# Moving the network's first up step and group 0's rows ahead, on one core

### What is the reference?

```python
# experts: rows of expert e
h = np.maximum(x[mask] @ w1[e], 0.0)
out[mask] = gate_w[mask, None] * eom[mask, e, None] * (h @ w2[e])
# network
h = x @ w_in
g = np.where(h >= 1, h, np.where(h <= -1, 0.0, (h + 1) ** 2 / 4.0))
return (g @ w_out).astype(np.float32)
```

### Which lines change?

The first up step, up(0, 0), moves from behind the last item into it, between its item_ht and its output. For that the activation of step 0 moves too: on DVE (split_gelu(0)) ahead of the last add_item, on ACT ahead of the wait for the last y_added. Group 0's blocks of rows move from the last two items (2, 3 and then 0, 1) to the third last and second last (0, 1 and then 2, 3), in each item one before the hidden layer of the next and one behind it. They all use bank 7 now, each waits for the low part of the one before, and the up steps use banks 4 and 7 where they used 4 and 5; the later groups' rows use banks 5 and 6. g_t is placed ahead of y_t1 in memory. The wait for all stores moves from POOL's end to SP's.

```diff
+UP_BANKS = (4, 7)
-ROWS_BANKS = ((7, 4), (6, 7), (6, 7))
-ROWS_BESIDE = ((2, 3), (0, 1))
+ROWS_BANKS = ((7, 7), (5, 6), (5, 6))
...
 # SP, at its end
+            for u in range(2):
+                sp.wait_ge(stored[u], 16 * NT // 2)
 # POOL, at its end
-            for u in range(2):
-                pool.wait_ge(stored[u], 16 * NT // 2)
 # ACT, item
                 evac_ht(i, first)
+                if ahead == 2:
+                    act.wait_ge(x_copied, ITEMS - 1)
+                    evac_rows(0, 0)
+                if ahead == 1:
+                    evac_rows(0, 2)
                 if ahead >= 1:
                     relu(i + 1, False)
-                if ahead < 2:
-                    act.wait_ge(x_copied, ITEMS - 1)
-                    for n in ROWS_BESIDE[ahead]:
-                        evac_rows(0, n)
                 if ahead >= 2:
                     evac_xt(i + 2, u)
+                if ahead == 2:
+                    evac_rows(0, 1)
+                if ahead == 1:
+                    evac_rows(0, 3)
 # ACT, the network
-            act.wait_ge(y_added, ITEMS)
...
                     square_and_high(g * FC2 + f)
+                    if g == 0 and f == 0:
+                        act.wait_ge(y_added, ITEMS)
 # DVE, item
                 evac_ht(i)
+                if ahead in (1, 2):
+                    low_rows(0, 4 - 2 * ahead)
                 if ahead >= 2:
                     evac_xt(i + 2, u, k + 1)
+                if ahead == 2:
+                    low_rows(0, 1)
+                if ahead == 1:
+                    low_rows(0, 3)
+                if ahead == 0:
+                    split_gelu(0)
                 if not first:
                     dve.wait_ge(y_added, i)
-                if ahead < 2:
-                    for n in ROWS_BESIDE[ahead]:
-                        low_rows(0, n)
                 add_item(i, u)
 # PE, group_rows
-                if m >= 2:
+                if m == KC:
+                    pe.wait_ge(y_added, ITEMS)
+                if g == 0 and m >= 1:
+                    pe.wait_ge(ytl_done, m)
+                elif g > 0:
                     pe.wait_ge(ytl_done, m - 1)
 # PE, item
                 item_ht(i, first)
+                if ahead in (1, 2):
+                    group_rows(0, 4 - 2 * ahead)
                 if ahead >= 1:
                     hidden(i + 1, 1 - u, False)
                 if ahead >= 2:
                     item_xt(i + 2, u, k + 1, False)
-                if ahead < 2:
-                    for n in ROWS_BESIDE[ahead]:
-                        group_rows(0, n)
+                if ahead in (1, 2):
+                    group_rows(0, 5 - 2 * ahead)
+                if ahead == 0:
+                    pe.wait_ge(w_ready, CPU * (E + 1))
+                    up(0, 0)
                 output(i, u, unit_base(i, 1), isinstance(i, int) and i < 2)
 # PE, up
-                if n == 1:
-                    pe.wait_ge(y_added, ITEMS)
 # PE, ahead of the network's loop
-            pe.wait_ge(w_ready, CPU * (E + 1))
-            up(0, 0)
```

More of the change, by code:

```diff
@@ L207, in build @@
     ffn = [late]
+    g_t = place("g_t", [P, 2, 2, BANK], F32R, ffn)
     y_ts = [place("y_t0", [P, 2, KC, GROUP * P], F32R, rows_at), place("y_t1", [P, 2, KC, GROUP * P], F32R, ffn)]
-    g_t = place("g_t", [P, 2, 2, BANK], F32R, ffn)
     g_a = place("g_a", [P, 2, BANK], F32, rows_at)
@@ L753, in _ @@
                 item(i, i % 2, i // 2, False, ITEMS - 1 - i)
-            act.wait_ge(y_added, ITEMS)
             def square_and_high(n):
                 act.wait_ge(over_done, 2 * (n + 1))
-                act.activation(ps[:, 4 + n % 2, :], g_a[:, n % 2, :], ACT.Square, bias=half[:], scale=0.5)\
+                act.activation(ps[:, UP_BANKS[n % 2], :], g_a[:, n % 2, :], ACT.Square, bias=half[:], scale=0.5)\
                     .then_inc(sq_done, 1)
@@ L766, in square_and_high @@
                     act.wait_ge(f2_done, n - 1 - (n - 2) // FC2)
-                act.activation(g_t[:, n % 2, 0, :], ps[:, 4 + n % 2, :], ACT.Copy).then_inc(gh_done, 1)
+                act.activation(g_t[:, n % 2, 0, :], ps[:, UP_BANKS[n % 2], :], ACT.Copy).then_inc(gh_done, 1)
             def outputs(g):
@@ L1088, in low_rows, with split_gelu @@
                                   ALU.subtract).then_inc(ytl_done, 1)
+            def split_gelu(n):
+                h_ps = ps[:, UP_BANKS[n % 2], :]
+                dve.wait_ge(f_done, n + 1)
+                if n >= 2:
+                    dve.wait_ge(gl_done, n - 1)
+                dve.tensor_scalar(g_a[:, n % 2, :], h_ps, -1.0, 1.0, ALU.max, ALU.min).then_inc(over_done, 1)
+                dve.tensor_scalar(g_b[:, n % 2, :], h_ps, -1.0, 0.0, ALU.add, ALU.max).then_inc(over_done, 1)
+                dve.wait_ge(over_done, 2 * (n + 1))
+                dve.wait_ge(sq_done, n + 1)
+                dve.tensor_tensor(h_ps, h_ps, g_b[:, n % 2, :], ALU.add).then_inc(g_done, 1)
+                dve.wait_ge(gh_done, n + 1)
+                dve.tensor_tensor(g_t[:, n % 2, 1, :], h_ps, g_t[:, n % 2, 0, :].bitcast(F32),
+                                  ALU.subtract).then_inc(gl_done, 1)
             def item(i, u, k, first, ahead):
                 evac_ht(i)
+                if ahead in (1, 2):
+                    low_rows(0, 4 - 2 * ahead)
                 if ahead >= 2:
                     evac_xt(i + 2, u, k + 1)
+                if ahead == 2:
[4 more added lines that the diff above has]
+                    split_gelu(0)
                 if not first:
                     dve.wait_ge(y_added, i)
-                if ahead < 2:
-                    for n in ROWS_BESIDE[ahead]:
-                        low_rows(0, n)
                 add_item(i, u)
@@ L1121, in _ @@
                 for f in range(FC2):
[L1123 to L1135, removed]
+                    if g > 0 or f > 0:
+                        split_gelu(g * FC2 + f)
                     if f in ROWS_AT and g + 1 < GROUPS:
@@ L1422, in output, with up @@
                 last.then_inc(item_done, 1)
+            wi = weights[:, 0].rearrange("p a (k f) -> p a k f", k=KC)
+            def up(g, f):
+                n = g * FC2 + f
+                if f == 0:
+                    pe.wait_ge(ytl_done, (g + 1) * KC)
+                if n >= 2:
+                    pe.wait_ge(gl_done, n - 1)
+                for k in range(KC):
+                    for j, (a, b) in enumerate(((0, 0), (0, 1), (1, 0))):
+                        last = mm(ps[:, UP_BANKS[n % 2], :], wi[:, a, k, f * P:(f + 1) * P], y_ts[g % 2][:, b, k, :],
+                                  start=(k == 0 and j == 0), stop=(k == KC - 1 and j == 2))
+                last.then_inc(f_done, 1)
             def item(i, u, k, first, ahead):
                 item_ht(i, first)
+                if ahead in (1, 2):
+                    group_rows(0, 4 - 2 * ahead)
                 if ahead >= 1:
@@ L1444, in _ @@
                 item(i, i % 2, i // 2, False, ITEMS - 1 - i)
-            wi = weights[:, 0].rearrange("p a (k f) -> p a k f", k=KC)
             wo = weights[:, 1].rearrange("p a (k f) -> p a k f", k=FC2)
[L1450 to L1453, removed]
-                if n == 1:
-                    pe.wait_ge(y_added, ITEMS)
[L1456 to L1462, removed]
             def down(g, f, tiles=range(GROUP)):
```

### Where does the old version spend its time?

One profiled execution on the slowest core, in us unless ns is written; L12 is line 12 of the kernel. 1 busy time (PEld: TensorE's weight loads), 2 busy tenths in 40 slices (PEclk: granted clock), 3 DMA queues, 4 the chain that ended last, 5 costly groups with the idle time before them and its releaser, 6 DMA issues.

```text
span 848.1 us, 13736 instructions
## 1 busy us (share of the span) xinstructions
PE 806.5 (95%) x4370; PEld 677.9 (80%) x4371; DVE 434.6 (51%) x765; ACT 398.1 (47%) x787; POOL 348.4 (41%) x343
## 2 busy tenths in 40 slices
PE   7999999999999966999999999999999999999994
PEld 4788888888888845888888888877888888888883
DVE  4777777777777885222212212235445444554542
ACT  4888888888888836332222223222223322332222
POOL 6335554355542107878857857774000100010001
PEclk9999999999999987999999999999999999999998
DMA  4334423323210227599959859674000100010001
GB/s 107 107 113 153 112 96 96 105 75 99 77 46 19 75 95 261 210 329 353 309 198 320 274 198 348 247 257 139 2 1 1 49 1 1 0 50 1 1 0 50
DMA packets 45428, 105.43 MB, mean 124 GB/s; under 512 B 5200, under 2 KB 12880, under 8 KB 44368
## 3 DMA queue, kind: packets, MB, share of 16 engines
q1 hardware_dynamic: 29584, 60.92, 22.2%
q0 software_dynamic: 15808, 44.04, 15.6%
HBM read 92.37 MB, written 6.29 MB: 116 GB/s over the span
## 4 chain that ended last, share of the span: by engine, by line
PE 83%; ACT 8%; issue 5%; DVE 3%; POOL 1%; ACTq 0%; DVEq 0%; POOLq 0%
PE ps L1473 15%; PE ps L1460 15%; PE ps L1420 12%; PE ps L1400 12%; PE ps L1227 6%; PE ps L1213 3%; PE ps L1243 3%; PE ps L1214 3%; PE ps L1241 3%; ACT qk_t L592 2%; PE ps L1168 2%; PE ps L1410 2%; ACT prob L603 2%; ACT p_t L629 2%; PE ps L1255 2%
## 5 line engine op out<-in xcount | busy, mean ns | idle before, releaser
L394 POOL TENSOR_TENSOR weights<-raw_w,weights 128x2048 fp32r<-128x2048 f32 x34 | 157.2, 4626 | 49.6 <-DMA weights<-in_moe_w 35.0
L1473 PE MATMUL ps<-weights,g_t 128*128 128x512 f32 x576 | 141.2, 394 | 2.5 <-DVE g_t L1134 2.5
L1460 PE MATMUL ps<-y_t,weights 128*128 128x512 f32 x576 | 139.3, 391 | 0.0
L1473 PEld LDWEIGHTS ps<-weights,g_t 128*128 128x128 f32 x576 | 107.3, 188 | 27.3 <-DVE g_t L1134 4.2
L1460 PEld LDWEIGHTS ps<-y_t,weights 128*128 128x128 f32 x576 | 108.1, 188 | 23.8
L907 DVE TENSOR_TENSOR p_t<-ps,p_t 128x384 fp32r<-128x384 f32 x192 | 99.1, 552 | 44.2 <-ACT p_t L629 42.5
L1400 PE MATMUL ps<-weights,x_t 128*128 x456 | 111.2, 400 | 1.7 <-DVE x_t L1067 1.7
L1420 PE MATMUL ps<-weights,h_t 128*128 x456 | 109.4, 396 | 1.7 <-issue 1.7
L565 POOL DMA_INDIRECT out<-y_sb,order_u x12 | 11.8, 979 | 240.7 <-ACT y_sb L776 238.9
L760 ACT ACTIVATE ps<-g_a,half 128x512 f32<-128x512 f32 x48 | 33.4, 695 | 149.1 <-DVE g_b L1129 149.1
L1400 PEld LDWEIGHTS ps<-weights,x_t 128*128 128x128 f32 x456 | 85.3, 191 | 20.1 <-issue 2.3
(11 more groups left out here) (176 smaller groups left out, 1073.9 us busy)
## 6 DMA issues: line engine op xcount, KB each, us to landing
raw_w<-in_moe_w SPq DMA_DIRECT2D x32, 1024.0 KB, 5.9
weights<-in_moe_w POOLq DMA_DIRECT2D x28, 1024.0 KB, 9.2
qk_t<-qk_t SPq DMA_DIRECT2D x32, 192.0 KB, 2.6
raw_w<-in_moe_w_in SPq DMA_DIRECT2D x4, 1024.0 KB, 6.0
weights<-in_moe_w_in POOLq DMA_DIRECT2D x4, 1024.0 KB, 8.5
raw_w<-in_moe_w_out SPq DMA_DIRECT2D x4, 1024.0 KB, 7.7
weights<-in_moe_w_out POOLq DMA_DIRECT2D x4, 1024.0 KB, 12.3
raw<-in_q SPq DMA_DIRECT2D x16, 192.0 KB, 3.2
```

Of the source, the lines that this page charges most:

```text
L394: pool.tensor_tensor(weights[:, unit % 2, 1, c * CHUNK:(c + 1) * CHUNK], low_chunk(unit, c), high_chunk(unit, c).bitcast(F32), ALU.subtrac ...
L1460: last = mm(ps[:, 4 + n % 2, :], wi[:, a, k, f * P:(f + 1) * P], y_ts[g % 2][:, b, k, :], start=(k == 0 and j == 0), stop=(k == KC - 1 and ...
L1473: last = mm(ps[:, t, :], g_t[:, n % 2, a, t * P:(t + 1) * P], wo[:, b, f, :], start=(f == 0 and j == 0), stop=(f == FC2 - 1 and j == 2))
```

### What were the times without the change?

| | |
|---|---|
| time of the profiled execution | 850.05 us |
| its span | 848.1 us |
| PE busy | 806.5 us (95%) |
| DVE, ACT, POOL busy | 434.6, 398.1, 348.4 us |
| chain that ended last: PE, ACT, issue, DVE, POOL | 83%, 8%, 5%, 3%, 1% |
| PE busy from 580 to 840 us | 257.40 of 260 us, granted clock 1.00 |
| last issue of a store ends | 841.29 us |

### What did the forecast say?

The prediction took PE to bound the kernel at the seam, idle there twice. Its sum was 850.8 - 3.4 (gaps) + 0.3 (w_in stall) - 0.2 (SP wait) = 847.5 us, range 846.1 to 849.0.

### Faster or slower?

The kernel now needs 0.59% less time.

The changed kernel took 845.36 us (median of 4 runs, 844.65 to 846.72), the kernel before 850.64 us (the median of four, with one execution more than in the first section): a ratio of 0.9941, with a 95% interval of 0.9929 to 0.9953. The gain is 5.3 us by the medians (4.0 to 6.0 us by the interval), where 3.3 us was predicted. A second measurement gave 844.78 against 850.44 us, 0.9934 (0.9920 to 0.9947).

A forecast was written before the change was run, and what follows sets the result against it.

The forecast's parts named there:

- The missed step: Program end: moving the wait for the stores to SP touches only the tail behind the last store, saving 0.2 us.
- The two gaps at the seam: PE's waits before the last item's outputs (1.72 us) and first down step (1.69 us) both go, saving 3.4 us.
- The stall on w_in: Before up(0, 0): PE would wait for w_in's last split, which ends at 558.04, costing 0.3 us.
- w_out's first split: Before the first down step: moves some 1.5 us later, ending about 568.8, with 2 us to spare.
- the strongest way to "not faster": Before the first down step: w_out's first chunk lands another 6 us later, the step loses 3.9 us, time 851.4 us.

### Why the prediction had the direction and the gaps, but 2 us too little

The change took 5.3 us off (850.64 to 845.36; 5.7 in a second measurement), where 3.3 was forecast. It comes from two places that add up: PE's two waits between the expert layer and the network (the seam) are filled, which is worth 3.8 us by itself, and the tail behind the last store is 2.0 us shorter. The prediction priced the first nearly right and missed the second.

**The missed step: moving the wait for the stores was called worth 0.2 us, and it is worth 2.0.** The argument was that it touches only what stands behind the last store. It does, but the tail was 6.81 us long, and that was not asked about. With 2.0 in the place of 0.2 the forecast's own sum gives 845.7 us. POOL issued the last store, waited 1.8 us for it to land, and then ran a closing drain of 4.56 us. With the wait on SP the landing passes under the drain, which begins to count at POOL's last issue. The old kernel with only this wait moved took 848.18 instead of 850.13 us; the new one with the wait left on POOL took 846.30 us. When POOL waited for the second last store only, it was held 0.5 us and the end came 0.6 us later behind its last issue. With one store fewer on POOL the last issue came 1.5 us earlier in the trace and the kernel took 1.6 us less, though by the intervals of the times alone that is not quite clear. In the seven traces in which POOL waits for no store, the span ends 4.8 us behind its last issue; in the two in which it waits for all, 6.8. All of this follows from "the end is POOL's last issue, or its last wait if that is later, plus 4.6 us and the little that closes the program". The clue was in the trace of the kernel before: 6.8 us without any busy engine behind the last row of POOL, and the transfer behind the last store over by about 843.

**The two gaps at the seam: right in kind, a little small.** The prediction had PE idle for 1.72 us before the last item's outputs and 1.69 us before the first down step, and had up(0, 0) fill the first while the activation hides under the outputs. Both gaps are gone: h_t is ready 0.6 us before the outputs start and g_t 3.8 us before the down step. The net sum was 3.1 us, 3.4 less 0.3 for a stall. The trace gives 3.52 us from the third last item's transposes to the first down step, and the changed kernel with the wait left on POOL took 846.30 us, 3.8 less than the old one's 850.13 beside it (3.1 to 5.4 by the interval, which holds the forecast too). What the trace has above the forecast, 0.4 us, is explained by how idle time was read. A row's idle time counts from the end of the row before, and a matmul row's end lies behind the point where the next one could have started: eight transposes are drawn 1.04 us long, but in an unbroken stream the next work starts 0.79 to 0.88 us after they start. So the gap of 1.72 us takes about 0.2 us more than that from the stream. With the second gap it is the same: twelve up products are drawn 2.88 us long and the next work starts 2.72 us after they start, so 1.69 us is about 0.16 us short. By the Trainium skill (Perfetto Trace Analysis, Tensor Engine Instruction (MATMUL, LD_WEIGHTS)) the end of a TensorE instruction in a profile is estimated and not observed; the rows here, which overlap the next group by 0.15 to 0.25 us wherever PE is busy, agree.

**The stall on w_in: right.** The prediction had PE wait 0.3 us for w_in's last split (made by POOL) before up(0, 0). Measured, it was about 0.2 us: the last split of w_in ended at 560.87 and up(0, 0) started at 560.93. With both last blocks of rows behind the hidden layer, the split was done 0.23 us before up(0, 0) and the stall was gone. w_out's first split, forecast at 568.8 with 2 us to spare, came at 570.38 with 1.7 us to spare in an execution that ran 1.5 us late. So the strongest way to "not faster", a first chunk of w_out that lands another 6 us later, did not occur.

**What the rows' new place does.** The early up step and the spread rows give their gain only together. With the up step early but the rows in the last two items, PE waited 2.79 us for the rows' low parts; the kernel took 848.60 us, 0.4 us more than the tail alone gives. With the rows spread but the up step late, the gap before the outputs grew to 2.59 us, and the kernel took 850.58 us, the time of the old kernel although the tail's 2 us were in it. In both the gap was paid twice, by the idle time and by a granted clock of 0.50 behind it. The new banks and g_t's new place were not varied by themselves, so no run shows whether they are worth anything of their own.

### What carries over to other kernels?

Read what stands behind the last store as a chain of its own: which engine ends last, what it waits for, and what it still has to do after that wait. Here POOL had a closing drain of 4.6 us, so the final wait belongs on another engine, and POOL's last issue is to come as early as it can. Work that is to fill a gap must have its own inputs ready before the gap: moving up(0, 0) together with the rows was worth 3.8 us, and moving it without them nothing (848.60 us against 848.18, the wait for the stores on SP in both). And measure a matmul gap from start to start against an unbroken stretch, not from the drawn end.

### What was not expected of the hardware?

POOL's closing drain took 4564 ns in each run in which POOL waited for stores first, and ended 4.5 to 4.6 us behind POOL's last issue where it didn't. The other engines' drains were over earlier: in the changed kernel SP's took 13 ns, ACT's 0.63 us, DVE's 0.73 us and PE's, from 832.5, 3.70 us, while POOL's ended at 843.8. What POOL does in it, no row shows.

At the seam, behind products without a break, gaps of 1.7 us left TensorE's granted clock at 1.00 (2.4 GHz). Gaps of 2.59 and 2.79 us at the same place were each followed, about 1.1 us after work had begun again, by some 3.4 us at 0.50 (1.2 GHz), which cost 1.5 to 1.6 us. These are one trace each; that the longer gap is the cause fits all of them, but no run varied it by itself.

The first 12 products of the first item, behind the gathers, begin at the 1.2 GHz level. How late the clock rises differs between executions of the same kernel: they took 5.48 us in the changed kernel's first profile and 4.76 us in its second, 4.51 us in the kernel before. Here is the kernel before, then the changed kernel's first profile:

```profile
326.21 4.51 PE L1400 MATMUL ps<-weights,x_t 128*128 x12 [1.75 <-DVE x_t L1067]
```

```profile
326.63 5.48 PE L1415 MATMUL ps<-weights,x_t 128*128 x12 [1.75 <-DVE x_t L1071]
```

From 330 to 332 us the granted clock was 1.00 in the kernel before and 0.50 in the changed one. With the item's next steps the late clock makes 1.2 of the 1.5 us by which the changed kernel's profiled execution ran late before the change even acts, and this lateness is why its span fell by 4.1 us where the median time fell by 5.3.
